# Turning an expert's intermediate rows through memory instead of on TensorE

### Which function is being tuned?

```python
out_attn = attention in chunks of 64 tokens            # 4608 tokens, 8 heads of 64
x = _moe_ref(out_attn)                                 # 512 -> 2048 -> 512
# second mixture, with D = 512, E = 8 experts, F = 1024
do_compute = (x @ w_skip) > 0
xc = x[do_compute]
e_idx = argmax(xc @ w_gate, axis=1)
gate_w = softmax(xc @ w_gate)[arange, e_idx]
for e in range(E):
    mask = e_idx == e
    h = np.maximum(xc[mask] @ w1[e], 0.0)              # rows x 1024
    y[mask] = gate_w[mask, None] * (h @ w2[e])         # rows x 512
out[do_compute] = xc + y
```

### What does the change do?

An expert's first tile, and the two tiles ahead of the loops, keep the TensorE turn. For each further tile (`next_tile`) VectorE turns each 32x32 block of a half out of `h_ps` into `h_blocks`; a transfer on ScalarE's queue writes the 256 KB to memory (rows of 2 KB), a second one, once the first has landed, reads them back into `h_moved` in pieces of 512 bytes, so that the blocks lie turned; ScalarE then takes the high part with `max` in one instruction, and VectorE the low part in four. The rows of `w2` are laid out in the order that this leaves. TensorE's order becomes: both halves of `up` of tile k+1, the second half of `down` of tile k, then the first half of `down` of tile k+1, which goes to `y_ps[1]` but for one matmul and is added to `x_held` by one more VectorE instruction. The matmuls of a tile stay 48.

```diff
-            def expert_tile(k, e, par, next_par, last=False):
-                turn_h(k, 0)
-                weights_by(e, EXPERT_JOBS // 2)
-                up(par, 1)
-                turn_rows(k + 1)
...
-                down(par, range(ET // 2))
-                turn_h(k, 1)
...
-                first_half(k + 1, next_par)
-                pe.wait_ge(hl_done, 2 * k + 2)
-                down(par, range(ET // 2, ET))
+            def next_tile(k, par):
+                pe.wait_ge(xl_done, k + 2)
+                for f in range(FH):
+                    pe.wait_ge(blocks_ready, 2 * k + f + 1)
+                    up(par, f)
+                pe.wait_ge(hl_done, 2 * k + 2)
+                down(par, range(ET // 2, ET - 2))
+                turn_rows(k + 2)
+                down(par, range(ET - 2, ET))
+                moved_down(k + 1, par)
+            def moved_down(k, par):
+                ts = range(ET // 2)
+                pe.wait_ge(half_taken, k)
+                pe.wait_ge(hh_done, 2 * k + 1)
+                for t in ts:
+                    for n, w in enumerate((W2L, W2H)):
+                        pe.matmul(y_ps[1][:, :], HH[:, t, :], w[par][:, t, :], start=t == 0 and n == 0, stop=False)
+                pe.wait_ge(hl_done, 2 * k + 1)
+                for t in ts[:-1]:
+                    pe.matmul(y_ps[1][:, :], HL[:, t, :], W2H[par][:, t, :], start=False, stop=t == ts[-2])
+                pe.wait_ge(y_ready, 16 * k + 32)
+                pe.matmul(y_ps[0][:, :], HL[:, ts[-1], :], W2H[par][:, ts[-1], :], start=True, stop=False).then_inc(ey_half, 1)
...
+            def write_h(k, f):                                   # ScalarE
+                act.wait_ge(blocks_ready, 2 * k + f + 1)
+                act.dma_start(h_turned[f].rearrange("a i q n -> (a i) (q n)"), h_blocks[:, f, :]).then_inc(h_written, 16)
+            def read_h(k, f):
+                act.wait_ge(hl_done, 2 * k + f - 1)
+                act.wait_ge(h_written, 32 * k + 16 * f + 16)
+                act.dma_start(h_moved[:, f, :].rearrange("p (a n) -> p a n", a=4),
+                              h_turned[f].rearrange("a i q n -> (i q) a n")).then_inc(h_back, 16)
+            def hi_of_moved(k, f):
+                if f == 0:
+                    act.wait_ge(ey_half, k)
+                act.wait_ge(h_back, 32 * k + 16 * f + 16)
+                act.activation(by_blocks(HH[:, 4 * f:4 * f + 4, :]), in_blocks(h_moved[:, f, :]),
+                               ACT.Relu).then_inc(hh_done, 1)
+            def next_tile(k):
+                write_h(k + 1, 0)
+                read_h(k + 1, 0)
+                write_h(k + 1, 1)
+                hi_of_x(k + 2)
+                hi_of_moved(k + 1, 0)
+                read_h(k + 1, 1)
+                copy_next(k + 2)
+                hi_of_moved(k + 1, 1)
...
+            def turn_blocks(k, f):                               # VectorE
+                dve.wait_ge(eh_done, 2 * k + f + 1)
+                dve.wait_ge(h_written, 32 * k + 16 * f - 16)
+                dve.transpose(h_blocks[:, f, :], h_ps[f][:, :]).then_inc(blocks_ready, 1)
+            def next_tile(k):
+                turn_blocks(k + 1, 0)
+                turn_blocks(k + 1, 1)
+                lo_of_x(k + 2)
+                lo_of_moved(k + 1, 0)
+                finish(k)
+                take_rows(k + 1)
+                stage_records(k + 2)
+                renew_records(k + 2)
+                lo_of_moved(k + 1, 1)
+                dve.wait_ge(rows_taken, k + 2)
+                dve.wait_ge(ey_half, k + 2)
+                dve.scalar_tensor_tensor(x_held, y_ps[1][:, :], held[:, 1:2].bitcast(F32), x_held, ALU.mult,
+                                         ALU.add).then_inc(half_taken, 1)
```

More of the change, by code:

```diff
@@ L181, in chunked_attention_moe @@
         w_out_lo = WL[1][:, :].rearrange("p (t n) -> p t n", t=FT)
-        wide_free = 3 * DM + F // FH
         raw2 = [expert_raw[:, n * STAGE:(n + 1) * STAGE] for n in range(4)]
@@ L190, in chunked_attention_moe, with by_lane, in_order, by_blocks @@
         h_rows = wide[:, 3 * DM:3 * DM + F // FH]
-        x_next = wide[:, wide_free:wide_free + DM]
+        x_next = wide[:, 4 * DM:5 * DM]
+        h_blocks = wide[:, 5 * DM:5 * DM + F].rearrange("p (f n) -> p f n", f=FH)
+        h_moved = wide[:, 5 * DM + F:5 * DM + 2 * F].rearrange("p (f n) -> p f n", f=FH)
+        assert 5 * DM + 2 * F == (E + 1) * DM and F == FH * 512
+        def by_lane(a):
+            return a.rearrange("p (b i q) -> p q b i", q=4, i=32)
+        def in_order(a):
+            return a.rearrange("p (q b i) -> p q b i", q=4, i=32)
+        def by_blocks(a):
+            return a.rearrange("p b (a j) -> p a b j", j=32)
+        def in_blocks(a):
+            return a.rearrange("p (a b j) -> p a b j", a=4, j=32)
         XH = TH[:, 0:DM].rearrange("p (k n) -> p k n", k=KT)
@@ L306, in chunked_attention_moe @@
         eh_turned = sem("eh_turned")
+        blocks_ready = sem("blocks_ready")
+        h_written = sem("h_written")
+        h_back = sem("h_back")
+        ey_half = sem("ey_half")
+        half_taken = sem("half_taken")
         hh_done = sem("hh_done")
@@ L880, in up, with turn_h @@
                     mm.then_inc(eh_done, 1)
-            def turn_h(k, f):
-                pe.wait_ge(relu_done, 2 * k + f + 1)
+            def turn_h(n, f):
+                pe.wait_ge(relu_done, 2 * n + f + 1)
                 for t in range(4):
@@ L892, in down @@
                                        start=t == 0 and n == 0, stop=t == ET - 1 and n == 2)
-                if ET - 1 in ts:
-                    mm.then_inc(ey_done, 1)
+                    if t == ET // 2 - 1:
+                        mm.then_inc(ey_half, 1)
+                    if t == ET - 1:
+                        mm.then_inc(ey_done, 1)
+            def moved_down(k, par):
[10 more added lines that the diff above has]
+                pe.matmul(y_ps[0][:, :], HL[:, ts[-1], :], W2H[par][:, ts[-1], :], start=True, stop=False).then_inc(ey_half, 1)
             def first_half(k, par):
@@ L898, in first_half, with first_down, second_down, first_tile @@
                 up(par, 0)
-            def last_tile(k, e, par, next_par):
-                turn_h(k, 0)
+            def first_down(k, par):
+                pe.wait_ge(hl_done, 2 * k + 1)
+                pe.wait_ge(y_ready, 16 * k + 32)
+                down(par, range(ET // 2))
+            def second_down(k, par):
+                pe.wait_ge(hl_done, 2 * k + 2)
+                down(par, range(ET // 2, ET))
+            def first_tile(k, e, par):
+                turn_h(e + SOON, 0)
                 weights_by(e, EXPERT_JOBS // 2)
+                pe.wait_ge(blocks_ready, 2 * k)
                 up(par, 1)
@@ L906, in last_tile @@
                 weights_by(e, EXPERT_JOBS)
-                pe.wait_ge(hl_done, 2 * k + 1)
-                pe.wait_ge(y_ready, 16 * k + 32)
-                down(par, range(1))
-                turn_h(k, 1)
-                down(par, range(1, ET // 2))
-                pe.wait_ge(hl_done, 2 * k + 2)
-                down(par, range(ET // 2, ET))
-                first_half(k + 1, next_par)
-            def expert_tile(k, e, par, next_par, last=False):
-                turn_h(k, 0)
-                weights_by(e, EXPERT_JOBS // 2)
-                up(par, 1)
-                turn_rows(k + 1)
-                weights_by(e, EXPERT_JOBS)
-                pe.wait_ge(hl_done, 2 * k + 1)
-                pe.wait_ge(y_ready, 16 * k + 32)
-                down(par, range(ET // 2))
[L926 to L929, removed]
-                pe.wait_ge(hl_done, 2 * k + 2)
-                down(par, range(ET // 2, ET))
+                first_down(k, par)
+                turn_h(e + SOON, 1)
+            def next_tile(k, par):
[3 more added lines that the diff above has]
+                    up(par, f)
+                pe.wait_ge(hl_done, 2 * k + 2)
+                down(par, range(ET // 2, ET - 2))
+                turn_rows(k + 2)
+                down(par, range(ET - 2, ET))
+                moved_down(k + 1, par)
             turn_rows(0)
@@ L982, in expert @@
                 last = pe.value_load(bounds[0:1, e + E + 3:e + E + 4], min_val=0, max_val=N // P + E)
+                first_tile(lo, e, par)
                 with pe.If(last > lo):
                     with pe.Fori(lo, last) as k:
-                        expert_tile(k, e, par, par)
+                        next_tile(k, par)
                 if more:
-                    expert_tile(last, e, par, 1 - par, more)
-                else:
-                    last_tile(last, e, par, 1 - par)
+                    weights_by(e + 1, EXPERT_JOBS // 4)
+                    pe.wait_ge(blocks_ready, last * 2 + 1)
+                    first_half(last + 1, 1 - par)
+                second_down(last, par)
             for e in range(E):
@@ L1134, in relu2, with hi_of_h, read_ends, first_tile @@
                 act.wait_ge(eh_done, 2 * k + f + 1)
```

(80 more changed lines are left out.)

1 line of the change is left out of this document (added).

### Where does the old version spend its time?

One profiled execution on the slowest core, in us unless ns is written; L12 is line 12 of the kernel. 1 busy time (PEld: TensorE's weight loads), 2 busy tenths in 40 slices (PEclk: granted clock), 3 DMA queues, 4 the chain that ended last, 5 costly groups with the idle time before them and its releaser, 6 DMA issues.

```text
span 1312.2 us, 20850 instructions
## 1 busy us (share of the span) xinstructions
PE 1305.5 (99%) x6950; PEld 1152.5 (88%) x6950; DVE 915.6 (70%) x2165; ACT 790.1 (60%) x1777; POOL 363.5 (28%) x330
## 2 busy tenths in 40 slices
PE   9999999999999999999999999999999999999999
PEld 8998999999998999999899999988887888888887
DVE  5767979798897979789797978867649763233232
ACT  4766858677675858677585867745448652222222
POOL 6223323232333323233342424211121111111111
DMA  7432313131131303122131313143629631111110
GB/s 286 148 130 82 113 35 111 29 121 49 53 113 37 112 27 124 45 66 100 41 109 41 109 45 100 34 144 85 245 93 331 237 123 40 48 40 40 47 40 27
DMA packets 61578, 124.66 MB, mean 95 GB/s; under 512 B 11848, under 2 KB 20296, under 8 KB 61360
## 3 DMA queue, kind: packets, MB, share of 16 engines
q1 hardware_dynamic: 44496, 88.98, 20.7%
q10 hardware_dynamic: 10880, 20.97, 4.6%
q0 software_dynamic: 6112, 13.56, 3.3%
HBM read 99.14 MB, written 27.08 MB: 96 GB/s over the span
## 4 chain that ended last, share of the span: by engine, by line
PE 98%; DVE 1%; ACT 0%; POOL 0%; issue 0%; DVEq 0%; ACTq 0%
PE h_ps L765 31%; PE y_ps L780 30%; PE h_ps L877 13%; PE y_ps L891 13%; PE pair_ps L746 4%; PE pair_ps L728 2%; PE pair_ps L885 2%; PE t_ps L735 1%; PE t_ps L863 1%; PE h_ps L681 0%; PE pair_ps L716 0%; PE pair_ps L689 0%; PE y_ps L707 0%; PE pair_ps L707 0%; PE pair_ps L946 0%
## 5 line engine op out<-in xcount | busy, mean ns | idle before, releaser
L765 PE MATMUL h_ps<-rows_t_hi,weights_lo 128*128 128x384 f32 (+1 forms) x772 | 261.1, 338 | 0.2 <-DVE rows_t_lo L1246 0.2
L765 PE MATMUL h_ps<-rows_t_hi,weights_hi 128*128 128x384 f32 (+1 forms) x772 | 260.4, 337 | 0.0
L765 PE MATMUL h_ps<-rows_t_lo,weights_hi 128*128 128x384 f32 (+1 forms) x772 | 259.1, 336 | 0.0
L1313 DVE SCALAR_TENSOR_TENSOR products<-scratch,wide 128x512 f32<-128x512 f32 x297 | 238.9, 805 | 7.4
L780 PE MATMUL y_ps<-weights_hi,g_lo 128*128 128x512 f32 x576 | 228.6, 397 | 1.2 <-DVE g_lo L1292 1.0
L780 PE MATMUL y_ps<-weights_lo,g_hi 128*128 128x512 f32 x576 | 226.6, 393 | 0.0
L1073 ACT ACTIVATE scratch<-h_ps 128x384 f32<-128x384 f32 x192 | 94.5, 492 | 218.8 <-PE h_ps L765 217.2
L780 PE MATMUL y_ps<-weights_hi,g_hi 128*128 128x512 f32 x576 | 225.7, 392 | 0.0
L1292 DVE TENSOR_TENSOR g_lo<-scratch,g_hi 128x384 fp32r<-128x384 f32 x192 | 123.8, 645 | 80.0 <-ACT g_hi L998 76.9
L998 ACT ACTIVATE rows_t_hi<-pair_ps 64x256 fp32r<-64x256 f32 (+2 forms) x195 | 86.1, 441 | 116.8 <-PE pair_ps L885 113.2
L765 PEld LDWEIGHTS h_ps<-rows_t_hi,weights_lo 128*128 128x128 f32 x772 | 145.2, 188 | 12.2 <-DVE rows_t_lo L1246 4.4
(11 more groups left out here) (189 smaller groups left out, 2497.1 us busy)
## 6 DMA issues: line engine op xcount, KB each, us to landing
qk_raw<-in_qk SPq DMA_DIRECT2D x60, 512.0 KB, 3.5
expert_raw<-in_w ACTq DMA_DIRECT2D x30, 512.0 KB, 6.3
expert_raw<-in_w SPq DMA_DIRECT2D x22, 512.0 KB, 6.1
out<-scratch SPq DMA_DIRECT2D x12, 768.0 KB, 3.7
x_rows<-scratch SPq DMA_DIRECT2D x12, 768.0 KB, 5.8
v_raw<-in_v SPq DMA_DIRECT2D x66, 128.0 KB, 2.1
scratch<-in_w ACTq DMA_DIRECT2D x10, 512.0 KB, 5.7
wide<-in_w_out SPq DMA_DIRECT2D x7, 512.0 KB, 5.9
```

The lines of the kernel that those rows point to most:

```text
L765: mm = pe.matmul(h_ps[f % 2][:, begin:end], w[:, f // PAIR, kt, fs], x[:, z, kt, begin:end], start=kt == 0 and n == 0, stop=kt == KT - 1 a ...
L1313: dve.scalar_tensor_tensor(products[:, :], x2_sb[:, t, :], 1.0, gate_w[:, e, :], ALU.mult, ALU.mult, accum_out=logits[:, t, e:e + 1]).then ...
```

### What were the times without the change?

| what | before |
|---|---|
| profiled execution, time | 1314.01 us |
| its span | 1312.2 us |
| TensorE matmul busy | 1305.5 us, 99% of the span |
| TensorE, 1100 to 1300 us | busy 40.00 us of each 40 |
| chain that ended last | PE 98%, DVE 1% |
| ScalarE `max` of one half, 128x512 (L1135) | x61, mean 598 ns |
| ScalarE high part of one turned half, 128x512 (L998) | mean 598 ns |
| VectorE low part of one turned half, 128x512 (L1419) | x60, mean 690 ns |
| granted TensorE clock | 1.00 |
| DMA share from 1100 us on | 0.10 to 0.14 |

### What happened to the run time?

New time over old: 1.0191, so slower.

The changed kernel takes 1339.4 us (median of four runs, 1338.27 to 1340.06) against 1314.4 us before (four runs, 1313.03 to 1314.72; the 1314.3 above is the median of the first three): the ratio is 1.0191, 95% interval 1.0174 to 1.0209. The profiled execution spans 1337.4 us, against 1312.2 before.

A forecast was written before the change was run, and what follows sets the result against it. TensorE was taken to bound the expert stage. Dropping two turns saves 0.88 us a tile, waits of some 0.5 leave 0.35 to 0.5, over 20 tiles 7 to 10 us: 1305 us, range 1295 to 1326.

The forecast's parts named there:

- The step that failed: Moved tiles: chain about 12.0 us against 11.44 of matmuls, TensorE waiting some 0.5 a tile, counted over 20 tiles.
- The trip: Write to memory and read back between a tile's up and down halves: estimated 1.9 us and 2.7 us.
- The other terms: Rest of a tile's chain: up half 2.7 us, wait and block turn 1.1, high part 0.6, handovers 0.3, down half 2.7.
- a forecast gain of 7 to 10 us: Over 20 moved tiles, 0.35 to 0.5 of each tile's 0.88 us saving was to remain.
- The losing case that was named: Write and read together 5.8 us: a tile takes 13.2 us, 0.85 more, kernel 1331 us; slower had chance 0.36.
- Two turns cost a tile 0.88 us: TensorE's two turns of four transposes per moved tile: 0.44 us each, so a tile could fall to 11.44 us.
- The half of up that was dropped at the end: At the kernel's end, beside the last transfer: dropping this half was to give nothing.

### Why was the prediction wrong?

It forecast 1305 us (1295 to 1326) and faster; measured were 1339.4 us and slower by 1.9%. A moved tile is one whose `h` goes through memory; an expert's second tile is the first that can be moved.

**The main cause.** In three experts, the second tile stands right behind a first tile in which the next expert's weights are split and further ones loaded. There VectorE reached the block turn 5 us late, and the first half's matmuls waited 5.0 to 5.4 us instead of 0.76. After each such wait 12 matmuls took 4.5 to 5.3 us instead of 2.85, since the granted clock had fallen to 0.50, 1.2 GHz. The six tiles that hold these three places lost 22.7 of the 25 us. With the second tiles left on TensorE and the rest of the change kept, the kernel took 1321.9 us, 17.5 less. When useless matmuls filled those waits, the 12 behind them took 2.85 to 2.9 us again and the six tiles 5.8 us less, so it was the idling that had brought the clock down.

**The step that failed.** The prediction worked out one ordinary tile, a wait of 0.5 us, and multiplied it by all 20 moved tiles. Of the 20, three don't meet the trip with free engines: VectorE and ScalarE still owe splits, and ScalarE's queue still holds loads. The trace before told of it: TensorE went on without a wait there, but VectorE's last steps came 11.2 and 13.9 us apart by turns, the late ones right behind a first tile's splits (the splits ended and the last step began at 1026.9 us), and the DMA share was 0.97 from 1040 to 1050 us, where loads ran. The sum took these tiles for like the others. Nor does one obstacle explain it: with a first tile's last four splits cut short the kernel took 1339.3 us, with the loads cut short 1337.6, with the turn put ahead of the splits 1338.4. With the loads cut and the turn put ahead together it fell to 1325.6, since the waits became 1.9 to 2.6 us.

**The trip was sized too small.** Forecast were 1.9 us for the write and 2.7 for the read; from one issue to the next they took 2.05 and 3.05. Of the read's time 0.3 us is the 512-byte pieces: with rows of 2 KB its median was 2.6 instead of 2.9 us. The other terms were right together: 7.4 us forecast for both halves of matmuls, block turn, high part and handovers, 7.3 measured. So an ordinary moved tile came to 12.4 us, not 12.0, and lost 0.1 us against the tile before instead of gaining 0.35 to 0.5. That turned a forecast gain of 7 to 10 us into a loss of about 1.

**The losing case that was named** had write and read at 5.8 us together in every tile, and 1331 us, with the read's full time put at 3.1 where the row of the nearest transfer says 3.4. The side was right and the way wrong: the trip took 5.1 us in an ordinary tile. The range ended at 1326 us, below this case, though a slower kernel had been given a chance of 0.36.

**What was right.** Two turns cost a tile 0.88 us, and that can be had: with one more half of up, 2.7 us, between the block turn and its use, moved tiles took 11.56 us on average against 12.33, a gain of 0.77. The half of up that was dropped at the end gave nothing: from the last tile's last step to the end of the span it was 4.7 us before and after.

**A small term was missed.** Tiles without a trip pay too, since VectorE must count the trip's semaphores up for them. In the changed kernel that took 0.17 us at most such tiles and 0.57 at one. In the best version, which moves only third and later tiles, it took about 0.6 us at three tiles and less at the others, and putting it on TensorE's transposes brought that version from 0.9984 to 0.9963 of the kernel before; the two intervals just touch.

### What carries over to other kernels?

When work moves from the bounding engine to a chain over other engines and a queue, price that chain at every place where it occurs, above all behind a stage in which those engines and that queue are full; a mean tile doesn't tell it. Look for all obstacles at such a place before judging one, since removing one of two changed next to nothing here. Here the change pays only where the engines are free (from the third tile on) and with a further half of up ordered in front of the result's use: 1311.6 us against 1315.6 beside it, 0.9963 (0.9950 to 0.9976), a gain of 0.4%.

### What did the runs show of the hardware?

- After 5.0 to 5.4 us without matmuls the granted clock was 0.50, and the next 12 matmuls took 4.5 to 5.3 us instead of 2.85. With 4.1 us of that time filled by useless matmuls, the 12 took 2.85 to 2.9. Shorter idle times went either way: with the first block turn put ahead of the splits, the 12 matmuls took 4.4 us after 1.84 us idle; with the loads cut short as well, they took 4.4 after 1.88 us but 2.85 after 2.41 and 2.55 us, and the mean clock from 1020 to 1060 us stayed at 1.00.
- A 256 KB write landed after 2.05 us alone and after 4.99 us when it was issued 0.6 us behind a 512 KB load on the same queue, with the DMA share at 0.96. Whether the queue's order or the shared bandwidth delayed it is open.
- Where TensorE jumped over a block of code that had been made longer, it idled 3.63 us (one more half of up ordered ahead) and 4.93 us (waits filled). The cause is open. In both runs the two instruction queues carried one packet each from 996 to 1005 us, when the DMA engines were 87% and 90% busy with the queue that holds the loads, and in the changed kernel they carried none there; but the kernel before has the same two packets in the same stretch, at 87%, and TensorE didn't idle. So a fetch of code behind the loads is a guess that no run tested.
